# A soft-MoE dispatch softmax with per-batch maxima, three exchanged weight slots and 4 KB weight rows

### What is the reference?

```python
def _moe_ref(x, phi, w1, w2):
    logits = x @ phi                                  # 2304 x 32
    d = np.exp(logits - logits.max(0, keepdims=True)) # over the tokens
    d /= d.sum(0, keepdims=True) + 1e-09
    slot_input = (d.T @ x).reshape(E, S_per_e, D)
    for e in range(E):
        h = np.maximum(slot_input[e] @ w1[e], 0.0)
        slot_out[e] = h @ w2[e]
    c = np.exp(logits - logits.max(1, keepdims=True)) # over the slots
    c /= c.sum(1, keepdims=True) + 1e-09
    return c @ slot_out.reshape(n_slots, D)

x = attention(q, k, v, w_phi)      # features exp(proj - max), exp(-proj + max); num / den
x = _moe_ref(x, phi, w1, w2)
return _moe2_ref(x, w_gate, w1, w2)   # sum over e of P[:, e] * (relu(x @ w1[e]) @ w2[e])
```

### Which lines change?

The dispatch softmax takes its maximum per row (one batch and slot) from the PSUM banks of the logits, and ScalarE exponentiates those banks straight away; the exponentials are transposed into `d_tok`. The maximum over the four batches of a slot enters afterwards, as a factor per row, exp(row maximum - overall maximum), in the sum and in the scale of `spart`. The transposes of the plain logits, and with them `l_tok` of the combine softmax, come behind the accumulation of `spart`. Three new slots in memory that held `hs1`, `hT0` and `hT1`, and before that a part of `x`, take chunks 39 to 41 once `d.T @ x` is done; those three tensors move into the first three slots to be used up. The host lays both `w2` arrays out so that a chunk's row in a partition is 4 KB in one piece, where it was two pieces of 2 KB. Attention's order on VectorE and TensorE is changed, and three counts of `keep_warm` before the last weight groups.

```diff
+SWAPPED = 3
...
+    if NSLOT <= n < NSLOT + SWAPPED:
+        return n, 1
     return SLOT_ORDER[n % NSLOT], n // NSLOT + 1
...
-                else SL0 - SLOT if i == BELOW else C3 - N * 4 - 2 * D * 4)
-             for i in range(NSLOT)]
+                else SL0 - SLOT if i == BELOW else C3 - N * 4 - 2 * D * 4 if i < NSLOT else X0 + P * 4 + D * 4 + F * 4 + SLOT * (i - NSLOT))
+             for i in range(NSLOT + SWAPPED)]
+    hs1, hT0, hT1 = [at(name, shape, SL0 + SLOT * SLOT_ORDER[i])
+                     for i, (name, shape) in enumerate((("hs1", [P, F]), ("hT0", [P, FT, P]), ("hT1", [P, FT, P])))]
...
-            if n >= NSLOT:
+            if s >= NSLOT:
+                eng.wait_ge(spart_ready, 1)
+            elif n >= NSLOT:
 
                 eng.wait_ge(chunk_used, SLOT_ORDER.index(s) + 1)
             hf, r, g = n % CHUNKS // 16, n % 16 // 4, n % 4
             if n < CHUNKS:
                 eng.dma_start(wslot[s][:, :], w1_c[4 * hf + g, r]).then_inc(slot_loaded[s], 16)
             elif n < 2 * CHUNKS:
-                eng.dma_start(wslot[s][:, :].rearrange("p (i d) -> p i d", i=2), w2_c[4 * hf + g, r]).then_inc(slot_loaded[s], 16)
+                eng.dma_start(wslot[s][:, :], moe_w2[4 * hf + g, r]).then_inc(slot_loaded[s], 16)
...
-                sp.dma_start(w2first[:, 2 * i:2 * i + 2, :], w2c_c[0, i]).then_inc(w2first_loaded[i], 16)
+                sp.dma_start(w2first[:, 2 * i:2 * i + 2, :].rearrange("p i d -> p (i d)"), moe2_w2[0, i]).then_inc(w2first_loaded[i], 16)
...
-                    sp.dma_start(w2raw[:, w % 2, :], w2b_c[e, w]).then_inc(w2_loaded[w % 2], 16)
+                    sp.dma_start(w2raw[:, w % 2, :], moe2_w2[e, w // 2][:, D * (w % 2):D * (w % 2) + D]).then_inc(w2_loaded[w % 2], 16)
...
-            act.wait_ge(lgp_ready, 2)
+            act.wait_ge(cmax_found, 1)
+            A(ex_l[:, :S // 2], ps[4][:, :S // 2], ACT.Exp, bias=sm[:, 1:2], accum_out=sm[:, 2:3]).then_inc(d_exp, 1)
+            A(ex_l[:, S // 2:S], ps[5][:, :S // 2], ACT.Exp, bias=sm[:, 1:2], accum_out=sm[:, 3:4])
+            A(ex_l[:, S:S + LEFT], ps[5][:, S // 2 - LEFT:S // 2], ACT.Exp, bias=sm[:, 1:2]).then_inc(d_exp, 1)
+
+            A(lg[:, :S // 2], ps[4][:, :S // 2], ACT.Copy)
             A(lg[:, S // 2:S], ps[5][:, :S // 2], ACT.Copy)
             A(lg[:, S:S + LEFT], ps[5][:, S // 2 - LEFT:S // 2], ACT.Copy).then_inc(lg_act, 1)
 
-            act.wait_ge(d_shift, 1)
-            A(d_tok[:, :, :], d_tok[:, :, :], ACT.Exp).then_inc(d_exp, 1)
-
+            act.wait_ge(cmax_spread, 1)
             act.wait_ge(cmax_stored, 1)
-            A(ex_l[:, :], lg[:, :S], ACT.Exp, bias=sm[:, 1:2], accum_out=sm[:, 2:3]).then_inc(d_exp, 1)
+            A(sm[:, 24:25], ps[1][:, 0:1], ACT.Exp, bias=sm[:, 0:1]).then_inc(group_scaled, 1)
 
             act.wait_ge(ltok_shift, 1)
             A(c_tok[:, :, :], l_tok[:, :, :], ACT.Exp).then_inc(c_exp, 1)
 
             act.wait_ge(spart_ready, 1)
             act.wait_ge(dsum_inverted, 1)
-            A(spart[:, :], ps[2][:, :], ACT.Copy, scale=sm[:, 3:4]).then_inc(spart_stored, 1)
+            A(spart[:, :], ps[2][:, :], ACT.Copy, scale=sm[:, 27:28]).then_inc(spart_stored, 1)
...
                     divide(u - 1, 0)
                 if own:
                     largest(u, 0, 2)
+                    shift(u, 0, 2)
                 if prev:
                     divide(u - 1, 1)
-                if own:
-                    shift(u, 0, 2)
-                if prev:
                     divide(u - 1, 2)
                 if own:
                     largest(u, 1, 0)
+                    largest(u, 1, 1)
                 if prev:
                     divide(u - 1, 3)
                 if own:
                     shift(u, 1, 0)
-                    largest(u, 1, 1)
                 if prev:
                     divide(u - 1, 4)
...
             dve.wait_ge(lgp_ready, 1)
-            V.tensor_copy(lg[:, :S // 2], ps[4][:, :S // 2]).then_inc(lg_dve, 1)
-            dve.wait_ge(lg_dve, 1)
-            dve.wait_ge(lg_act, 1)
-
-            V.reduce_max(sm[:, 0:1], lg[:, :S], AX.X).then_inc(cmax_found, 1)
+            V.reduce_max(sm[:, 25:26], ps[4][:, :S // 2], AX.X)
+            dve.wait_ge(lgp_ready, 2)
+            link(V.reduce_max(sm[:, 26:27], ps[5][:, :S // 2], AX.X))
+            V.tensor_scalar(sm[:, 1:2], sm[:, 25:26], sm[:, 26:27], -1.0, ALU.max, ALU.mult).then_inc(cmax_found, 1)
+            V.tensor_tensor(sm[:, 0:1], sm[:, 25:26], sm[:, 26:27], ALU.max).then_inc(cmax_stored, 1)
+
+            def full_tiles(dst, src):
+                return V.tensor_copy(dst[:, 0:BT * B, :].rearrange("p (g j) s -> p j g s", g=B), src[:, :].rearrange("p (j g s) -> p j g s", j=BT, g=B))
+
+            def left_tiles(dst, src):
+                for half in range(2):
+                    rows = slice(64 * half, 64 * half + 64)
+                    ins = V.tensor_copy(dst[rows, BT * B:NT, :], src[rows, :P].rearrange("p (a h s) -> p a h s", a=2, h=2)[:, :, half, :])
+                return ins
+
+            dve.wait_ge(dtok_ready, 1)
+            full_tiles(d_tok, ps[6]).then_inc(d_stored, 1)
             dve.wait_ge(cmax_row, 1)
-            V.tensor_reduce(out=sm[0:1, 48:48 + NS], in_=ps[4][0:1, 0:P].rearrange("p (g s) -> p s g", g=4), axis=AX.X, op=ALU.max).then_inc(cmax_all, 1)
+            V.tensor_reduce(out=sm[0:1, 48:48 + NS], in_=ps[0][0:1, 0:P].rearrange("p (g s) -> p s g", g=4), axis=AX.X, op=ALU.max).then_inc(cmax_all, 1)
             dve.wait_ge(cmax_all, 1)
             V.tensor_scalar(rowt[0:1, :].rearrange("p (g s) -> p g s", g=4), sm[0:1, 48:48 + NS].unsqueeze(1).broadcast_to([1, 4, NS]),
                             -1.0, None, ALU.mult).then_inc(cmax_negated, 1)
-
-            def by_token(dst, src):
-
-                V.tensor_copy(dst[:, 0:BT * B, :].rearrange("p (g j) s -> p j g s", g=B), src[0][:, :].rearrange("p (j g s) -> p j g s", j=BT, g=B))
-                for half in range(2):
-                    rows = slice(64 * half, 64 * half + 64)
-                    ins = V.tensor_copy(dst[rows, BT * B:NT, :], src[1][rows, :P].rearrange("p (a h s) -> p a h s", a=2, h=2)[:, :, half, :])
-                return ins
+            left_tiles(d_tok, ps[7]).then_inc(d_stored, 1)
+            dve.wait_ge(d_exp, 2)
+            dve.wait_ge(group_scaled, 1)
+            V.scalar_tensor_tensor(out=sm[:, 28:29], in0=sm[:, 2:3], scalar=sm[:, 3:4], in1=sm[:, 24:25], op0=ALU.add, op1=ALU.mult).then_inc(group_summed, 1)
+            dve.wait_ge(dsum_ready, 1)
+            link(V.tensor_scalar(sm[:, 29:30], ps[1][:, 8:9], 1e-9, None, ALU.add))
+            link(V.reciprocal(sm[:, 29:30], sm[:, 29:30]))
+            V.tensor_tensor(sm[:, 27:28], sm[:, 29:30], sm[:, 24:25], ALU.mult).then_inc(dsum_inverted, 1)
 
             dve.wait_ge(ltok_ready, 1)
-            link(by_token(l_tok, ps[6:8]))
-
-            dve.wait_ge(cmax_spread, 2)
-            V.tensor_tensor(d_tok[:, :, :], l_tok[:, :, :], ps[5][:, NS:2 * NS].unsqueeze(1).broadcast_to([P, NT, NS]), ALU.subtract).then_inc(d_shift, 1)
-            V.tensor_copy(sm[:, 1:2], ps[5][:, 0:1]).then_inc(cmax_stored, 1)
-
-            dve.wait_ge(d_shift, 1)
+            full_tiles(l_tok, ps[6])
+            link(left_tiles(l_tok, ps[7]))
             link(V.reduce_max(small18[:, 0, :], l_tok[:, :, :], AX.X))
             V.tensor_tensor(l_tok[:, :, :], l_tok[:, :, :], small18[:, 0, :].unsqueeze(2).broadcast_to([P, NT, NS]), ALU.subtract).then_inc(ltok_shift, 1)
-            dve.wait_ge(dsum_ready, 1)
-            link(V.tensor_scalar(sm[:, 3:4], ps[4][:, 0:1], 1e-9, None, ALU.add))
-            V.reciprocal(sm[:, 3:4], sm[:, 3:4]).then_inc(dsum_inverted, 1)
             dve.wait_ge(sin_ready, 1)
             V.tensor_copy(sinT[:, :, :], ps[3][:, :P].rearrange("p (k s) -> p k s", k=KT)).then_inc(sin_stored, 1)
...
                     numer(u - 1, 0)
                 if own:
                     project(u, 0, 2)
+                    project(u, 1, 0)
                 if prev:
                     numer(u - 1, 1)
                     numer(u - 1, 2)
                 else:
                     keep_warm(8, ps[6])
                 if own:
-                    project(u, 1, 0)
+                    project(u, 1, 1)
                 if prev:
                     numer(u - 1, 3)
-                else:
-                    keep_warm(8, ps[6])
-                if own:
-                    project(u, 1, 1)
-                if prev:
                     numer(u - 1, 4)
                 else:
-                    keep_warm(8, ps[6])
+                    keep_warm(16, ps[6])
                 if own:
...
-            pe.wait_ge(lg_dve, 1)
+            keep_warm(8, ps[3])
+
+            def by_token(src):
+                for j in range(BT + 1):
+                    if src is ex_l and j in (0, 2):
+                        pe.wait_ge(d_exp, 1 + j // 2)
```

(72 more changed lines are left out.)

### Where does the old version spend its time?

How to read it: one execution, slowest core, us unless ns; L and a number is a source line. 1 busy time by engine, 2 the same in 40 slices (tenths; PEclk the granted TensorE clock), 3 DMA queues, 4 the chain that set the end, 5 groups by cost and what they waited for, 6 DMA issues and landing times.

```text
span 1101.0 us, 19053 instructions
## 1 busy us (share of the span) xinstructions
PE 1086.3 (99%) x7865; PEld 889.1 (81%) x7865; DVE 481.5 (44%) x939; ACT 312.0 (28%) x669; POOL 8.4 (1%) x20
## 2 busy tenths in 40 slices
PE   8999999899999999999999999999999999999998
PEld 8999964577688888888888888888888888888886
DVE  6898852235553433334334333442343324433332
ACT  5566531222122333223212222222132212222210
POOL 1000000000000000000000000000000000000000
PEclk9999999999999999999999999999999999999999
DMA  7676349948531010011001100110011001000111
GB/s 258 225 267 228 112 159 359 384 165 249 158 96 39 20 49 10 1 29 39 11 1 29 49 1 3 34 43 1 1 39 39 1 1 40 18 1 32 45 48 48
DMA packets 39957, 91.65 MB, mean 83 GB/s; under 512 B 5184, under 2 KB 5440, under 8 KB 39872
## 3 DMA queue, kind: packets, MB, share of 16 engines
q1 hardware_dynamic: 39872, 90.42, 24.7%
HBM read 82.02 MB, written 4.72 MB: 79 GB/s over the span
## 4 chain that ended last, share of the span: by engine, by line
PE 96%; DMA 2%; ACT 1%; DVE 1%; issue 0%; SPq 0%; POOL 0%; POOLq 0%; ACTq 0%
PE ps L1111 24%; PE ps L1110 24%; PE ps L1109 24%; PE pj L1091 6%; PE pj L795 4%; PE ps L826 4%; PE ps L857 3%; PE ps L972 1%; PE ps L1044 1%; DMA wslot<-in_moe_w_dram 1%; PE ps L810 1%; PE ps L1004 1%; PE pj L910 1%; DMA w1late<-in_moe_w_dram 1%; PE pj L780 1%; PE ps L780 1%
## 5 line engine op out<-in xcount | busy, mean ns | idle before, releaser
L1111 PE MATMUL ps<-w2hl,hsp 128*128 128x512 f32 x1152 | 452.1, 392 | 0.0
L1110 PE MATMUL ps<-w2hl,hsp 128*128 128x512 f32 x1152 | 450.6, 391 | 0.0
L1109 PE MATMUL ps<-w2hl,hsp 128*128 128x512 f32 x1152 | 449.2, 390 | 0.1
L715 DVE SCALAR_TENSOR_TENSOR hsp<-pj,hsp 128x384 fp32r<-128x384 f32 x382 | 191.0, 552 | 523.1 <-ACT hsp L465 523.1
L465 ACT ACTIVATE hsp<-pj 128x384 fp32r<-128x384 f32 x382 | 162.3, 492 | 650.5 <-PE pj L1091 650.5
L1111 PEld LDWEIGHTS ps<-w2hl,hsp 128*128 128x128 f32 x1152 | 216.2, 188 | 45.9
L1109 PEld LDWEIGHTS ps<-w2hl,hsp 128*128 128x128 f32 x1152 | 216.4, 188 | 43.6 <-issue 1.3
L1110 PEld LDWEIGHTS ps<-w2hl,hsp 128*128 128x128 f32 x1152 | 216.2, 188 | 42.0
L723 DVE SCALAR_TENSOR_TENSOR acc<-ps,p_cur,acc 128x512 f32<-128x512 f32 x126 | 93.6, 743 | 12.8 <-PE ps L1111 12.8
L1091 PE MATMUL pj<-ct,a_cur 128*128 128x384 f32 x288 | 68.2, 338 | 0.0
L1091 PEld LDWEIGHTS pj<-ct,a_cur 128*128 128x128 f32 x288 | 53.2, 187 | 9.4
(11 more groups left out here) (153 smaller groups left out, 512.0 us busy)
## 6 DMA issues: line engine op xcount, KB each, us to landing
wslot<-in_moe_w_dram SPq DMA_DIRECT2D x68, 512.0 KB, 7.0
w1late<-in_moe_w_dram SPq DMA_DIRECT2D x56, 256.0 KB, 5.4
w2raw<-in_moe_w_dram SPq DMA_DIRECT2D x56, 256.0 KB, 2.6
vb<-in_v_dram SPq DMA_DIRECT2D x8, 650.0 KB, 4.0
qT<-in_q_dram SPq DMA_DIRECT2D x8, 576.0 KB, 3.8
out_dram<-acc SPq DMA_DIRECT2D x16, 256.0 KB, 2.0
kT<-in_k_dram SPq DMA_DIRECT2D x7, 576.0 KB, 6.1
a_all<-ast SPq DMA_DIRECT2D x28, 128.0 KB, 2.3
```

The source lines that it names most:

```text
L715: V.scalar_tensor_tensor(out=hsp[par][:, 1, ft, :], in0=hidden_bank(n, ft)[:, :CH], scalar=0.0, in1=hsp[par][:, 0, ft, :].bitcast(FP32), o ...
L1109: M(ps[4 + tt][:, :], hi, w[:, 0, ft, :], start=(ft == 0), stop=False)
L1110: M(ps[4 + tt][:, :], hi, w[:, 1, ft, :], start=False, stop=False)
L1111: ins = M(ps[4 + tt][:, :], lo, w[:, 0, ft, :], start=False, stop=(ft == FT - 1))
```

### How long did it take before?

| what | before |
|---|---|
| time, median of 3 runs | 1102.73 us (1101.96 to 1103.21) |
| profiled execution: its time / its span | 1102.92 us / 1101.0 us |
| TensorE busy | 1086.3 us, 99% |
| VectorE / ScalarE busy | 481.5 us, 44% / 312.0 us, 28% |
| chain that ended last, by engine | PE 96%, DMA 2%, ACT 1%, DVE 1% |
| granted TensorE clock, mean | 1.000 |
| TensorE's longest wait on VectorE in attention (L795 for `kp`) | 1.3 us, once |

### What did the forecast say?

Where the change acts, the first mixture's weight stream, not TensorE, was taken to bound the kernel. Weight stream 3.5, dispatch softmax 0 and attention 0.2 summed to 3.7 us less, 1099.0 us, range 1096.6 to 1101.2 us.

### Faster or slower?

The kernel needs nearly the same time, 0.45% more.

The kernel became slower. Over 8 runs each, side by side, it takes 1106.76 us (1105.65 to 1111.08) against 1102.32 us (1101.16 to 1103.21); the ratio is 1.0045, 95% interval 1.0034 to 1.0056 (a ratio is taken over all the runs and need not be the quotient of the two medians). The forecast was 1099.0 us, faster.

The account below looks back on a forecast made before the run.

Parts of the forecast that it names:

- The weight stream: First mixture's `w2` chunks: three slots and 4 KB rows land the last group 4.0 us sooner; TensorE uses about 3.5 us.
- carries on into the loop behind: After the first mixture: the four chunks behind move too, so the gain passes into the full, unchanged loop.
- The dispatch softmax: Logits to weight products: product about 1.5 us earlier, but over 2.2 us of VectorE work on `l_tok` before `sinT`; counted 0.
- Attention's order: In attention, full of TensorE work: the new order saves at most the odd wait, 0.2 us.
- strongest way to the other side: Attention: TensorE waits 0.6 us for VectorE in each of eight units, 4.8 us, giving 1103.8 us; slower had chance 0.06.

### Why was the forecast wrong?

The forecast was 3.7 us less; measured are 4.4 us more. The main cause is a wait in the dispatch softmax that the forecast counted as nothing: ScalarE copies `spart` behind the exponential of the combine softmax, whose input the change makes late. Moving that copy, and the copy of `sinT` behind the same softmax on VectorE, ahead brought the ratio to the kernel before from 1.0045 down to 1.0008, some 4 us. A second loss, stops of TensorE in attention, cost 3.3 us and ate up what the weight stream gained. Of the forecast's three terms one held, one was put at nothing and cost the most, and one had the wrong sign.

**The weight stream, 3.5 us less: right.** The forecast let the three slots and the 4 KB rows bring the last weight group forward, and the smaller filler counts let TensorE use it. With the three slots, the 4 KB rows and the smaller filler counts alone, the kernel took 1098.68 us against 1101.96. The reasons held as well: the hole in the stream at 167 to 172 us was gone, the `w2` chunks ran at 400 to 420 GB/s instead of some 388, and the last weight group came 3.9 us sooner once an earlier start of that execution is taken off. That all of it carries on into the loop behind did not hold: a later wait for `w1late` grew from 0.5 to 1.3 us. How the gain divides between slots, rows and fillers was not measured.

**The dispatch softmax, counted as 0: the main error.** The step that failed reads that the product starts about 1.5 us earlier (it did), that VectorE's work on `l_tok` in front of `sinT` takes this back, and that nothing else stands in between. It followed VectorE's order and not ScalarE's. On ScalarE the exponential of the combine softmax stands ahead of the copy of `spart`, as it did before; before, its input was ready at 160.6 us and the copy came at 164.7, so the order cost nothing. The change makes that input from transposes that come behind the dispatch product, and so puts the whole combine softmax, copy, maximum, subtraction and exponential, between the product (done at 166.5 us) and the copy of it (170.5 us). TensorE idles 3.8 us, and the granted clock then goes to 0.50, where the following 128 products take 15.5 us instead of 13.9; the forecast had no term for the clock. With the copy of `spart` put ahead of the exponential, and the copy of `sinT` ahead of the maximum and subtraction, the changed kernel took 1101.97 us against 1101.96 of the kernel before: some 4 us of the loss are gone, and in its trace those products run at 1.00 again. In that trace the way from the transposes of `x` to the first weight product is 1.1 us shorter than before the change, so the new softmax gains a little once its place in the two queues is right. It was never run without the other parts.

**Attention's order, 0.2 us less: wrong.** The forecast took attention to be full of TensorE work, where the order saves at most the odd wait. Alone the new order took 1105.27 us against 1101.96, ratio 1.0033. The forecast's strongest way to the other side named this part, with 4.8 us, but by another mechanism: TensorE waiting 0.6 us for VectorE in each of eight units. In the trace of the changed kernel these waits stand in the first unit alone, 2.4 us instead of 1.3, so that it named the right part was luck. The runs showed two other mechanisms. The larger: SyncE issues a load for each finished projection, so the new order, which puts two projections back to back, also bunches `kT` and two weight chunks; TensorE then stops for up to 1.3 us inside runs of matmuls that have nothing to wait for. With the new order but the loads held to their old distance the kernel took 1102.39 us against 1102.05, and the gaps fell from 4.3 to 1.8 us. The smaller is the opening, where no work of an earlier unit stands between the projections: TensorE waits about 1 us more for VectorE, and the fillers come after this wait instead of in it. With the old places of the fillers the kernel took 1104.33 us against 1102.05, about 1 us less by the medians, within the noise of the two runs.

Why bunched loads stop TensorE is argued, not shown. In the trace of the changed kernel each of the six gaps begins 1 to 3 us behind a 16 KB packet of the instruction queue (packet in the microsecond from 81, gap at 82.84; from 98, gap at 99.82; from 114, gap at 116.20), which fits instructions that arrive late behind the loads. But most packets are followed by no gap: between 10 and 146 us there are 27 of them, and 28 in the kernel before, which has 1.55 us of gaps. The Trainium skill ("Runtime: NRT & Kernel Launch", section Instruction fetch mechanics) says that the sequencer fetches instructions by DMA in blocks of 16 KiB and that this is mostly hidden. The size agrees with the profile, 65 packets of 1.06 MB in all. No run moved the instruction queue by itself, so whether the fetch was hidden here stays open.

So the measured loss is made of some 4 us of new waits in the dispatch softmax and some 3.3 us in attention, against a gain of 3.3 us in the weight stream. The parts do not add up exactly. Attention and the stream cancel, so by them the kernel with the copies of `spart` and `sinT` put ahead should come out about 1 us below the kernel before, and it came out level with it. Its granted clock varied from run to run, and the two runs at 1.000 took 1099.88 and 1100.58 us. Inside the whole change the stream's gain was a little smaller: by the traces the stretch behind the weight products was 4.2 us shorter, of which the later wait for `w1late`, 2.2 us instead of 0.5, took 1.7 back. Why that wait grew was not followed.

### What carries over to other kernels?

When a change makes a value come later, look through the queue of every engine that reads it: an instruction that was harmless ahead of the critical one, because its input was always early, becomes the critical wait. Where a queue of loads is triggered by compute progress, reordering compute reorders the loads; look at their spacing in the timeline of issues before calling an order free. And when a change has several parts, run each by itself: here one part was worth 0.3% and was buried by the two others.

### What did the runs show of the hardware?

- TensorE stopped for 0.2 to 1.4 us at a time in matmul runs without any semaphore wait, and how much depended on when 512 KB loads were issued (4.26 us of such gaps in attention against 1.81 us with nothing but the loads moved).
- An idle stretch of 3.8 us on TensorE was followed by about 3.4 us at the granted clock of 0.50, although fillers and small products ran in between. In the opening, two idles of 1.0 to 1.4 us, 0.9 us of work apart, were followed by the same in two of five traces and not in the other three.
- Chunks with 4 KB rows in a partition moved at 400 to 420 GB/s, the same chunks in two rows of 2 KB at 379 to 394 GB/s (outside the holes; the second from 172 to 204 us, and one slice ahead of the hole reached 400). The kernels differ in slots and fillers too, so that the rows are the reason is likely, not shown.
